# Low parts of the softmax numerators computed on VectorE instead of GpSimd, with shifts and key sums moved to other steps

### Which function is being tuned?

```python
# q: 12288 tokens x 128; kv: 384 x 32 x 128; F = 2048
kv_pool = mean of kv over 4 x 4 windows                  # 768 keys
k = v = kv_pool @ w_sr
s = (q @ k.T) / sqrt(128)
s = s - s.max(-1)
a = exp(s)
a /= a.sum(-1) + 1e-09
x = a @ v
h = x @ w_in1
g = where(h >= 1, h, where(h <= -1, 0, (h + 1) ** 2 / 4))
y = g @ w_out1
h = y @ w_in2
out = (h / (1 + exp(-1.702 * h))) @ w_out2
```

### What was edited?

The low parts of the softmax numerators (`pt_lo`) move from GpSimd to VectorE, where the three subtractions of a tile stand after `normalise` and ahead of `x_lower`. Of the first tile, two stay on GpSimd and count on a semaphore of their own (`pt_lo_early`); the third goes to VectorE. The second and third pair of shifts move one step later (5 to 6 and 6 to 7), the second pair of key sums from step 3 to step 5, the third from step 4 to step 5, and `invert` from step 5 to step 6. The addition of 1e-9 to the row sums becomes a `tensor_scalar` with an immediate, so the `eps` tile goes away. In GpSimd's head the hand-written second iteration becomes a call of `iteration(2, 0)`.

```diff
--- before.py
+++ after.py
@@ -90,7 +90,6 @@
         fold_sum = sb(ctx, "fold_sum", [P, QUADS, QB])
         row_sum = sb(ctx, "row_sum", [SQ, SQ])
         inv_turned = sb(ctx, "inv_turned", [SQ, SQ])
-        eps = sb(ctx, "eps", [SQ, QB])
         inv_sum = sb(ctx, "inv_sum", [P, T])
         max_row = nc.dram_tensor("max_row", (QB, SQ), F32, kind="Internal").ap()
         inv_row = nc.dram_tensor("inv_row", (QB, SQ), F32, kind="Internal").ap()
@@ -160,6 +159,7 @@
         inv_stored = sem("inv_stored")
         inv_spread = sem("inv_spread")
         pt_hi_done = sem("pt_hi_done")
+        pt_lo_early = sem("pt_lo_early")
         pt_lo_done = sem("pt_lo_done")
         pv_done = sem("pv_done")
         x_done = sem("x_done")
@@ -313,37 +313,27 @@
                     nc.gpsimd.tensor_tensor(g1_lo[:, slot, :], g1[:, slot, :], g1_hi[:, slot, :].bitcast(F32),
                                             ALU.subtract).then_inc(g1_lo_done, 1)
 
-            def probs_lower(t, slot, p):
-                chunks = slice(2 * p, 2 * p + 2)
-                pool.wait_ge(pt_hi_done, t * PAIRS + (p + 1))
-                at_least(pool, pv_done, (t - 1) * KC + (2 * p + 2))
-                nc.gpsimd.tensor_tensor(pt_lo[:, chunks, :], s_sb[:, slot, chunks, :],
-                                        pt_hi[:, chunks, :].bitcast(F32), ALU.subtract).then_inc(pt_lo_done, 1)
-
             def iteration(it, half):
-                if is_tile(it - 1):
-                    for p in range(PAIRS):
-                        probs_lower(it - 1, 1 - half, p)
                 for k in range(U):
                     step(it, k)
                     if k == 3 and is_tile(it + 1):
                         q_lower(it + 1, 1 - half)
 
+            def probs_lower(p):
+                chunks = slice(2 * p, 2 * p + 2)
+                pool.wait_ge(pt_hi_done, p + 1)
+                nc.gpsimd.tensor_tensor(pt_lo[:, chunks, :], s_sb[:, 0, chunks, :],
+                                        pt_hi[:, chunks, :].bitcast(F32), ALU.subtract).then_inc(pt_lo_early, 1)
+
             q_lower(0, 0)
             q_lower(1, 1)
             w_lower(0)
             q_lower(2, 0)
-            for p in range(PAIRS):
-                probs_lower(0, 0, p)
+            probs_lower(0)
+            probs_lower(1)
             w_lower(1)
             w_lower(2)
-            for k in range(2, 5):
-                step(2, k)
-            q_lower(3, 1)
-            for p in range(PAIRS):
-                probs_lower(1, 1, p)
-            for k in range(5, U):
-                step(2, k)
+            iteration(2, 0)
             w_lower(3)
             iterations(pool, iteration)
 
@@ -395,7 +385,10 @@
                     at_least(pe, g2_hi_done, it * U - 29)
                     at_least(pe, x_done, t)
                 if c % 2 == 0:
-                    pe.wait_ge(pt_lo_done, t * PAIRS + (c // 2 + 1))
+                    if is_iteration(it, 2) and c < 4:
+                        pe.wait_ge(pt_lo_early, c // 2 + 1)
+                    else:
+                        pe.wait_ge(pt_lo_done, t * PAIRS + (c // 2 - 1))
                 three_passes(ps_o, v_hi[:, c, :], v_lo[:, c, :], pt_hi[:, c, :], pt_lo[:, c, :],
                              start=(c == 0), stop=(c == KC - 1)).then_inc(pv_done, 1)
 
@@ -545,7 +538,9 @@
                     act.wait_ge(scores_ready, t * KC + c + 1)
                     if c == 0:
                         at_least(act, part_sum_done, (t - 1) * PAIRS)
-                        at_least(act, pt_lo_done, (t - 1) * PAIRS)
+                        if t == 2:
+                            act.wait_ge(pt_lo_early, 2)
+                            act.wait_ge(pt_lo_done, 1)
                     copy(s_sb[:, slot, c, :], ps_s(c)).then_inc(s_early, 1)
 
             def exponential(t, slot, p):
@@ -646,7 +641,6 @@
 
             nc.vector.memset(row_max[:, :], 0.0).then_inc(rows_cleared, 1)
             nc.vector.memset(row_sum[:, :], 0.0).then_inc(rows_cleared, 1)
-            nc.vector.memset(eps[:, :], 1e-9).then_inc(rows_cleared, 1)
             for g in range(KG):
                 keys = slice(g * GK, (g + 1) * GK)
                 dve.wait_ge(kv_loaded[g], 16)
@@ -670,7 +664,7 @@
                 dve.wait_ge(scores_ready, it * KC + (c + 1))
                 if c == 0:
                     at_least(dve, pt_hi_done, (it - 1) * PAIRS)
-                    at_least(dve, pt_lo_done, (it - 1) * PAIRS)
+                    at_least(dve, pt_lo_done, (it - 1) * PAIRS - 2)
                 nc.vector.tensor_copy(s_sb[:, half, c, :], ps_s(c)).then_inc(s_evac, 1)
 
             def fold(dst, g):
@@ -726,12 +720,18 @@
                 nc.vector.tensor_reduce(row, fold_sum[0:SQ, :, :].rearrange("p g j -> p j g"), axis=AX.X,
                                         op=ALU.add).then_inc(row_sum_done, 1)
                 dve.wait_ge(row_sum_done, t + 1)
-                nc.vector.tensor_tensor(row, row, eps[:, :], ALU.add).then_inc(eps_added, 1)
+                nc.vector.tensor_scalar(row, row, 1e-9, None, ALU.add).then_inc(eps_added, 1)
                 dve.wait_ge(eps_added, t + 1)
                 nc.vector.reciprocal(row, row).then_inc(inverted, 1)
                 dve.wait_ge(inverted, t + 1)
                 at_least(dve, inv_stored, t * 16)
                 nc.vector.transpose(inv_turned[:, :], row_sum[:, :]).then_inc(inv_turned_done, 1)
+
+            def probs_lower(t, slot, p):
+                dve.wait_ge(pt_hi_done, t * PAIRS + (p + 1))
+                at_least(dve, pv_done, (t - 1) * KC + (2 * p + 2))
+                lower(pt_lo[:, 2 * p:2 * p + 2, :], s_sb[:, slot, 2 * p:2 * p + 2, :],
+                      pt_hi[:, 2 * p:2 * p + 2, :]).then_inc(pt_lo_done, 1)
 
             def normalise(t):
                 dve.wait_ge(pv_done, t * KC + KC)
@@ -780,17 +780,17 @@
                         fold_maximum(it)
                     if k == 4:
                         shift(it, half, 0)
-                    if k == 5:
+                    if k == 6:
                         shift(it, half, 1)
-                    if k == 6:
+                    if k == 7:
                         shift(it, half, 2)
                 if is_tile(it - 1):
                     if k == 3:
                         add_keys(it - 1, 1 - half, 0)
+                    if k == 5:
                         add_keys(it - 1, 1 - half, 1)
-                    if k == 4:
                         add_keys(it - 1, 1 - half, 2)
-                    if k == 5:
+                    if k == 6:
                         invert(it - 1)
 
             def iteration(it, half):
@@ -801,6 +801,9 @@
                     evacuate(it, half, c)
                 if is_tile(it - 2):
                     normalise(it - 2)
+                if is_tile(it - 1):
+                    for p in range(PAIRS):
+                        probs_lower(it - 1, 1 - half, p)
                 if is_tile(it - 2):
                     x_lower(it - 2, half)
                 for k in range(U):
@@ -810,7 +813,7 @@
             v_lower(0)
             k_lower(1)
             v_lower(1)
-            dve.wait_ge(rows_cleared, 3)
+            dve.wait_ge(rows_cleared, 2)
             for p in range(PAIRS):
                 maximum(0, 0, p)
             fold_maximum(0)
@@ -821,6 +824,7 @@
             for p in range(PAIRS):
                 add_keys(0, 0, p)
             invert(0)
+            probs_lower(0, 0, 2)
             maximum(1, 1, 2)
             fold_maximum(1)
             normalise(0)
@@ -842,6 +846,8 @@
             unit_upper(2, 5)
             unit_full(2, 5)
             for p in range(PAIRS):
+                probs_lower(1, 1, p)
+            for p in range(PAIRS):
                 maximum(2, 0, p)
             fold_maximum(2)
             unit_upper(2, 6)
```

### What did one profiled run look like?

One profiled execution on the slowest core, in us unless ns is written; L12 is line 12 of the kernel. 1 busy time (PEld: TensorE's weight loads), 2 busy tenths in 40 slices (PEclk: granted clock), 3 DMA queues, 4 the chain that ended last, 5 costly groups with the idle time before them and its releaser, 6 DMA issues.

```text
span 1345.3 us, 17190 instructions
## 1 busy us (share of the span) xinstructions
PE 1283.4 (95%) x5496; PEld 1037.9 (77%) x5496; DVE 1015.5 (75%) x1165; ACT 1022.4 (76%) x1083; POOL 1178.8 (88%) x481
## 2 busy tenths in 40 slices
PE   4577999999999999999999999999999999999988
PEld 2355888888888888888888888888888888878866
DVE  6888787797787887877877867878878778756433
ACT  3756777887878778788878888787887788786756
POOL 1677999999999999999999999999999999998760
PEclk9878999999999999999999999999999999999999
DMA  9100000000000000000000000000000000000000
GB/s 337 40 16 16 9 32 17 16 31 16 16 19 24 20 16 16 31 16 16 31 16 16 31 16 16 16 19 28 16 16 31 16 17 24 8 17 16 0 9 16
DMA packets 18605, 36.19 MB, mean 27 GB/s; under 512 B 3344, under 2 KB 3472, under 8 KB 18320
## 3 DMA queue, kind: packets, MB, share of 16 engines
q1 hardware_dynamic: 18576, 35.83, 8.1%
HBM read 29.43 MB, written 6.39 MB: 27 GB/s over the span
## 4 chain that ended last, share of the span: by engine, by line
PE 81%; POOL 7%; issue 5%; DVE 4%; DMA 2%; ACT 1%; SPq 0%; POOLq 0%; DVEq 0%; ACTq 0%
PE ps_ring L353 15%; PE ps_ring L355 15%; PE ps_ring L354 15%; PE ps_y L353 12%; PE ps_y L355 12%; PE ps_y L354 11%; POOL g_lo L306 3%; POOL g_lo L313 2%; POOL pt_lo L320 1%; DMA kv_sb<-in_kv_t 1%; DVE s_sb L707 1%; DMA key_max<-max_row 1%; DMA max_row<-max_turned 1%; DVE g_hi L751 1%; DVE g L758 1%
## 5 line engine op out<-in xcount | busy, mean ns | idle before, releaser
L313 POOL TENSOR_TENSOR g_lo<-g,g_hi 128x1024 fp32r<-128x1024 f32 x192 | 524.3, 2731 | 90.0 <-DVE g L758 82.2
L306 POOL TENSOR_TENSOR g_lo<-g,g_hi 128x1024 fp32r<-128x1024 f32 x181 | 437.2, 2415 | 4.1 <-ACT g_hi L577 4.1
L751 DVE SCALAR_TENSOR_TENSOR g_hi<-g,ps_ring 128x1024 fp32r<-128x1024 f32 x192 | 234.1, 1219 | 165.9 <-ACT g L591 159.4
L575 ACT ACTIVATE g<-ps_ring 128x1024 f32<-128x1024 f32 x192 | 197.2, 1027 | 188.7 <-PE ps_ring L355 188.5
L353 PE MATMUL ps_y<-g_hi,w_hi 128*128 128x512 f32 x768 | 307.2, 400 | 23.0 <-POOL g_lo L313 19.2
L355 PE MATMUL ps_y<-g_hi,w_lo 128*128 128x512 f32 x768 | 303.6, 395 | 0.0
L354 PE MATMUL ps_y<-g_lo,w_hi 128*128 128x512 f32 x768 | 300.8, 392 | 0.0
L758 DVE SCALAR_TENSOR_TENSOR g<-g,ps_ring 128x1024 f32<-128x1024 f32 x192 | 233.0, 1214 | 0.0
L584 ACT ACTIVATE g<-ps_ring 128x1024 f32<-128x1024 f32 x192 | 197.9, 1031 | 20.7 <-POOL g_lo L313 12.4
L591 ACT ACTIVATE g<-g 128x1024 f32<-128x1024 f32 x192 | 203.7, 1061 | 5.4
L577 ACT ACTIVATE g_hi<-ps_ring 128x1024 fp32r<-128x1024 f32 x192 | 196.1, 1021 | 5.4 <-PE ps_y L355 5.4
(11 more groups left out here) (69 smaller groups left out, 1743.3 us busy)
## 6 DMA issues: line engine op xcount, KB each, us to landing
kv_sb<-in_kv_t SPq DMA_DIRECT2D x12, 512.0 KB, 8.9
q_sb<-in_q_t SPq DMA_DIRECT2D x24, 256.0 KB, 3.7
key_max<-max_row SPq DMA_DIRECT2D x24, 256.0 KB, 3.4
inv_sum<-inv_row SPq DMA_DIRECT2D x24, 256.0 KB, 3.2
out_t<-y_sb SPq DMA_DIRECT2D x24, 256.0 KB, 3.5
w_raw<-in_moe_w_in SPq DMA_DIRECT2D x2, 1024.0 KB, 17.7
max_row<-max_turned SPq DMA_DIRECT2D x24, 2.0 KB, 1.3
inv_row<-inv_turned SPq DMA_DIRECT2D x24, 2.0 KB, 1.3
```

The costliest lines, as they stand in the source:

```text
L306: nc.gpsimd.tensor_tensor(g2_lo[:, slot, :], g2[:, slot, :], g2_hi[:, slot, :].bitcast(F32), ALU.subtract).then_inc(g2_lo_done, 1)
L313: nc.gpsimd.tensor_tensor(g1_lo[:, slot, :], g1[:, slot, :], g1_hi[:, slot, :].bitcast(F32), ALU.subtract).then_inc(g1_lo_done, 1)
L575: nc.scalar.activation(g2[:, slot, :], ps_h2(k), ACT.Gelu_apprx_sigmoid).then_inc(g2_done, 1)
L751: nc.vector.scalar_tensor_tensor(out=g1_hi[:, uu % 2, :], in0=g1[:, uu % 2, :], scalar=1.0, in1=ps_h1(k), op0=ALU.min, op1=ALU.max).then_i ...
```

### How long did it take before?

| | |
|---|---|
| time, median of 3 | 1347.17 us (1347.0 to 1348.18) |
| the profiled execution: time / span | 1347.17 us / 1345.3 us |
| PE busy | 1283.4 us (95%) |
| POOL busy | 1178.8 us (88%) |
| ACT busy | 1022.4 us (76%) |
| DVE busy | 1015.5 us (75%) |
| `pt_lo` on POOL | 72 instructions, 180.9 us, mean 2545 ns |
| chain that ended last, by engine | PE 81%, POOL 7%, issue 5%, DVE 4%, DMA 2%, ACT 1% |

### What was expected?

The prediction took TensorE to bound the loop. It added 18 us for a stall at the first score evacuation and 2 us net in the ramp to 1347 us, giving 1367 us, range 1343 to 1378.

### Did it help?

Change in run time: +1.6%.

| | before | after |
|---|---|---|
| median | 1347.43 us (4 runs) | 1369.31 us (4 runs) |
| profiled span | 1345.3 us | 1366.5 us |
| PE busy | 1283.4 us (95%) | 1273.1 us (93%) |
| POOL busy | 1178.8 us (88%) | 986.5 us (72%) |
| DVE busy | 1015.5 us (75%) | 1074.2 us (79%) |

The ratio is 1.0163, 95% interval [1.0145, 1.0180]: slower, by 22 us or 1.6%, which is clear of the noise. Of the 21.2 us between the two spans, 3.8 lie before the value product of tile 3, 20.2 in the 18 loop periods behind it, and the tail is 2.8 us shorter.

The account below looks back on a forecast made before the run.

Parts of the forecast that it names:

- TensorE sets the loop's time, so relieving GpSimd gives nothing: In the loop: TensorE is busy for all 1000 us, so taking three subtractions per tile from GpSimd cannot shorten it.
- The three added subtractions fit into VectorE's idle time: Before x_lo in the loop: VectorE idles 3.70 us, so three subtractions of about 1.2 us should be free.
- A deadline of 1.5 us at the first score copy: At the first score evacuation: it lands near 668.2, TensorE needs the bank at 669.77, leaving about 1.5 us.
- The stall: At the first score evacuation: third shift meets a GpSimd subtraction, 0.3 to 1.3 us, likeliest 0.9, in 20 iterations, +18 us.
- 1 us saved at the eps addition: At the addition of 1e-9 in the loop: 1 us saved, but spent before the first score evacuation.
- The head, +2 us: In the ramp: some 5 us of TensorE's GpSimd wait go, but three subtractions (3.5 to 6 us) delay VectorE's evacuation.
- The strongest case against it: Third shift falls between GpSimd instructions, no loop stall, ramp gives back 5 us: 1342 us; chance of faster 0.15.

### Why was the prediction right on the time, and where its reasons were not?

The main cause of the 22 us: moving `invert` and two of the three shifts to later steps doubles the VectorE work between its unit of step 6 and its first copy of a score chunk, from 4.86 to 9.66 us. The copy comes 3.1 us later; TensorE, which had 1.5 us of slack there, waits 1.5 us in every iteration of the loop, and a loop period is 1.7 us longer than with the old steps (53.55 against 51.86). With these steps put back alone, the changed kernel takes 1336.4 us instead of 1369.3: the placement costs 33 us. The same placement in the old kernel, and nothing else, takes it from 1349 to 1376 us.

- **TensorE sets the loop's time, so relieving GpSimd gives nothing: right.** Low parts on VectorE instead of GpSimd, with the old steps, 1336.4 us; low parts on GpSimd, with the same addresses, 1335.95 us. 192 us less work on GpSimd are worth nothing that can be measured.
- **The three added subtractions fit into VectorE's idle time: right.** They take 3.49 us together while GpSimd is idle, and VectorE still has 2.13 us idle behind them.
- **A deadline of 1.5 us at the first score copy: right**, and it was this reading, from two rows of the timelines, that gave the sign.
- **The stall: the mechanism half right, the size too small.** The forecast was 0.9 us in 20 iterations, +18 us, put down to the third shift's place and its meeting a GpSimd subtraction. The meeting came, 1.82 us instead of 1.2, about where it was expected. The step that failed is treating only this last instruction ahead of the deadline as the added cost: `invert` and the second shift were moved behind the unit of step 6 too. With `invert` alone moved up one step the kernel took 1356.6 us instead of 1369.3, so 12.7 us go with it, and the later shifts and key sums leave 20.2 us, near the 18 forecast. With the third shift alone taken from its place and put ahead of `invert`, it took 1458.6 us: both shifts then met a GpSimd subtraction, and the longer wait cost clock as well. What the third shift's late place costs alone stays open. The placement as a whole is +33 us, not +18.
- **"1 us saved at the eps addition": wrong.** The instruction with an immediate took 1.15 us after as the one with a tile took 1.16 us before; where it fell between two GpSimd instructions it took 0.16 us. It is the wait for GpSimd that takes the time, not the operand. The Trainium skill, page "SBUF — State Buffer", section "Who interferes with whom", says that `tensor_scalar` can contend with GpSimd for a shared pair of ports, in its two-port modes, as a `tensor_tensor` with both inputs in SBUF does against GpSimd's reads, and that the loser is blocked for the whole instruction. The rows of both forms agree: 0.16 us without a wait, and next to GpSimd subtractions of 2.4 us up to 2.2 us with the tile and 2.4 us with the immediate.
- **A term that was missing altogether: -11.6 us.** Without the 64-byte eps tile, seven tiles start 64 bytes lower, and the matmuls follow each other faster: 5.44 us a step instead of 5.53. With nothing but that tile allocated last, the old kernel takes 1335.8 us. The rows that the prediction used do not show it. A hint was in the trace of before: of matmuls of one shape, those of the scores took 389 ns and those on y_hi, a tile behind the small one, 396.
- **The head, +2 us: about right in size, at another place.** With the subtractions on VectorE and the old steps, the value product of tile 3 comes 2.5 us later than with them on GpSimd, and the tail gives 1.2 us back: 1.2 us by the spans, 0.5 by the medians. The 2.5 is rough, since two kernels with the same head reach this point 1.5 us apart (203.3 and 201.8). TensorE does wait less for GpSimd (3.13 us instead of 7.10) and more for VectorE, whose three subtractions take 5.63 us there; but the long wait, 7.69 us, is at the first score matmul of the iteration, and the one at the score copy, where the forecast put it, is 1.18 us.

The sum as measured is 1347.4 - 11.6 (addresses) + 0.6 (subtractions moved) + 32.9 (steps) = 1369.3 us. It closes because its terms are differences along one row of kernels; the kernel before, measured again beside the runs, took between 1347.4 and 1348.9 us, so a term is good to 1 or 2 us, and the 0.6 cannot be told from nothing. The prediction's 1347 + 18 + 2 = 1367 came close partly by luck: a cost sized 15 us too small met a gain of 12 us that it had not seen. The strongest case against it, that the third shift falls between GpSimd's instructions and nothing stalls, did not come: the shift took 1.82 us. At 1.2 us the wait of 1.49 would still have been near 0.9 (an estimate from these rows).

### What carries over to other kernels?

Where one engine is busy throughout, look for the points at which it takes something from another engine, and measure the slack at each: the distance between the other engine's last start and the moment of need. Then add up all that a change puts between the last point where the other engine was idle and that deadline, not just what stands next to it. And time a change of the memory map by itself: a diff that adds or drops a small tile has one hidden in it, and here it was worth half of the effect and of the other sign.
